# Split weights of the second MLP built once in the earlier stage and fetched from DRAM, in a chained attention and two-MLP kernel

## The chip, the cores and the metric

One core of a Trainium2 chip. The metric is the device time of one execution in microseconds (us), median of several runs.

## The reference

The kernel chains three layers for 4608 tokens of width 512, all in float32 (the `...` marks lines left out):

```python
p_packed = sm_attn(p, k, v)            # 32 packed queries per head
x = sm_attn(q, p_packed, p_packed)     # 8 batches, 8 heads, 576 x 64
...
g = x @ w_gate                         # gated MLP, d_ff = 1536
x = (g * (1.0 / (1.0 + np.exp(-g))) * (x @ w_val)) @ w_out
...
h = x @ w_in                           # ramp MLP, d_ff = 2048
g = np.where(h >= 1, h, np.where(h <= -1, 0.0, (h + 1) ** 2 / 4))
out = g @ w_out2
```

## The kernel before

TensorE works on float32 operands split into a rounded part and a remainder (`hi`, `lo`); each product is three matmuls: hi by hi, lo by hi, hi by lo (`three`, line 453). ScalarE makes the rounded part by a copy, GpSimd or VectorE the remainder by a subtraction.

One list of steps, written by the class `Order`, sets the order of work. Every engine walks the same list and carries out its part of each step, so each engine's queue is in the order of the list; semaphores join them.

**Rounds.** `round(r)`, for the 8 batches, runs the gated MLP of batch r in 24 slots. A slot is one `hidden` step (12 matmuls; ScalarE tanh, two VectorE operations) and, from slot 3 on, one `project` step (12 matmuls) of the tile three slots earlier; the last three projections of a round come after its last slot. On every second projection VectorE adds four banks to `x3`. Slots 1, 5, 9 and so on hold a `build` (16 matmuls into two PSUM banks), and behind it SyncE issues the gated weights of a later chunk (`load_w`), waiting for that build. `plan(r)` puts the attention of the next batch into the slots (none in the last round): `scores1` in slots 0 and 2, `soft1` (two maxima on VectorE, two exponentials on ScalarE) in slot 3, and so on. Four PSUM banks go round; `take(j)` waits until the user of the bank four places earlier in the list has freed it. A `hidden` step's banks are freed by its two VectorE operations.

**Ramp.** `ramp()` walks 48 pairs: 6 blocks of 768 tokens by 8 pairs of 128-wide slices of the 2048 hidden units. A pair is seven products by Strassen's scheme with the combinations of Winograd (P1 to P4; 7 x 6 matmuls of 384 columns into two banks), and four `unit` steps (36 matmuls of 512 columns) of the pair before. In the list of pair q the TensorE steps are P4 of q-1, P1, unit 0, P2, P6, unit 1, P5, P7, unit 2, P3, unit 3 (units of q-1; where q-1 starts a block, unit 0 comes behind P6). Between them ScalarE copies banks out (`keep`), VectorE adds (`sum`), and `first` and `second` make the ramp function: VectorE clips to -1..1, ScalarE squares, VectorE takes the maximum with the sum, ScalarE rounds it (`gh`), GpSimd subtracts (`gl`).

The weights of a pair need four sums of slices of `w_in` (`prep` step 0, VectorE, lines 851 to 857), rounded parts (steps 1 and 2, ScalarE) and remainders (steps 3 to 6, GpSimd). `prep` is done for every one of the 48 pairs, though only 8 pairs differ. In the last pair of a block the seven combinations of the next block's tokens are split too (`cut_x_hi`, ScalarE; `cut_x_lo`, VectorE, line 872). In the first block, `load_wo3` and `cut_wo3` fetch and split the second weight matrix; in the first pair of each later block, results of the block before are copied to `o_sb` and stored.

The list runs from the last projections straight into pair 0. Memory of the ramp lies over that of the rounds: `gated_done` holds the first users until the last projection and its additions are done.

Of the kernel before, what the change touches and what calls it, by code (L numbers as in the profile page):

```python
# [48 lines left out]
GR = 6  # L49
# [15 lines left out]
class Order:  # L65
# [68 lines left out]
    def plan(self, r):  # L134
# [5 lines left out]
        if x < B:  # L140
            for slot, name, g in ((0, "scores1", 0), (2, "scores1", 1), (3, "soft1", 0), (3, "soft1", 1),
# [35 lines left out]
    def round(self, r):  # L177
        at, waiting, unsent = self.plan(r), [], []
        banked = ("scores1", "soft1", "turn1", "recip1", "pack", "pack_T", "scores2", "back", "exp2", "norm2", "turn2")
        for slot in range(SLOTS):  # L180
            s = r * SLOTS + slot
            self.put("hidden", s, banks=(("silu", s + 1), ("y_ready", s + 1)))
# [15 lines left out]
        for s in waiting + [(r + 1) * SLOTS - 1]:  # L198
            self.project(s, unsent)
# [26 lines left out]
    def prep(self, q, *steps):  # L226
        if 0 < q < PAIRS:
            for k in steps:
                self.put("prep", q, k)

    def ramp(self):

        self.next_hi, self.next_lo, self.half_done = [], [], None
        for q in range(2):
            self.put("load_wo3", q)
        for q in range(PAIRS):
# [20 lines left out]
            self.prep(q + 1, 1)  # L257
            self.prep(q, 6)
            if q < NPAIR:
# [3 lines left out]
            if q:  # L263
                if (q - 1) % NPAIR == 0:
                    self.unit(q - 1, 0)
                self.unit(q - 1, 1)

# [6 lines left out]
            self.prep(q + 1, 2, 3)  # L274
            if q + 2 < PAIRS:
                self.put("load_w2", q + 2)
# [8 lines left out]
            self.prep(q + 1, 4)  # L285
# [21 lines left out]
def program(nc, qT, kT, v, pT, w_gate, w_val, w_out, w2_in, w2_out, out):  # L307
    x3_dram = nc.dram_tensor("x3_scratch", (P, KM, TOK), F32, kind="Internal").ap()
    order = Order()
    with ExitStack() as ctx, ExitStack() as gated_mem, ExitStack() as attention_mem:  # L310
# [28 lines left out]
        wi_mix, wi_lo = [[x] for x in sb_pair("wi_lo0", [P, 7, 2, P])]  # L339
# [17 lines left out]
        woh = sb("woh", [P, FT, DM], F32R, one)  # L357
        wo_raw, wol = sb_pair("wol", [P, FT, DM], one)
        g_hi, g_lo = ring("g_hi", 2, [P, KA, BANK], F32R, one), ring("g_lo", 2, [P, KA, BANK], F32R, one)
        a_hi = ring("a_hi", 2, [P, KA, S], F32R, one)  # L360
        a_raw, a_lo = ring_pair("a_lo", 2, [P, KA, S], one)
# [9 lines left out]
        total, clip = ([right(f"{name}{n}", [P, TT]) for n in range(2)] for name in ("total", "clip"))  # L371
# [4 lines left out]
        for tiles, x in zip((wi_mix, wi_lo), sb_pair("wi_lo1", [P, 7, 2, P])):  # L376
            tiles.append(x)
# [6 lines left out]
        acc2 = banks[2:]  # L384
# [24 lines left out]
        def gated_done(q):  # L409

            q.wait_ge("y_ready", B * SLOTS)
# [3 lines left out]
            for n in range(2):  # L415
# [10 lines left out]

        def x3_sent(q):
            for n in range(NX3):
                q.wait_ge(f"x3_{n}", 16 * len(range(n, B * HALVES, NX3)))
# [9 lines left out]
        def tensor(e):  # L439
# [18 lines left out]
            for name, *args, j in order.steps:  # L458
# [107 lines left out]
                elif name == "product":  # L566
# [3 lines left out]
                    q.wait_ge("wi_lo", 4 * n + (1, 1, 2, 2, 3, 3, 4)[c])  # L570
                    if product == "P1":
                        q.wait_ge("y_ready", B * SLOTS)
# [6 lines left out]
                    elif product == "P2":  # L579
                        q.wait_ge("y_ready", B * SLOTS)  # L580
# [7 lines left out]
                    ps = bank[0 if product in ("P1", "P6", "P7") else 1]  # L588
# [3 lines left out]
                elif name == "unit":  # L592
# [5 lines left out]
                    for c in range(JT):  # L598
                        m = JT * tokens + c
                        if i == 0 and k < 2:  # L600
                            q.wait_ge("x3_added", KM * B * NB * HALVES)
# [7 lines left out]
        def scalar(e):  # L609
            q = Queue(e, sems)  # L610
            for name, *args, j in order.steps:
# [73 lines left out]
                elif name == "prep" and args[1] in (1, 2):  # L685
                    n, k = args
                    hi = wi_hi[n % 2]
                    if n:
                        gated_done(q)
                    q.wait_ge("product", made(n - 2, "P4"))  # L690
                    q.wait_ge(f"wi_in{n % 2}", 32 * (n // 2 + 1))
                    if k == 1:
                        e.activation(hi[:, 0:2].rearrange("p c k f -> p (c k) f"), wi_raw[n % 2][:, 0], ACT.Copy
                                     ).then_inc(sems["wi_hi"], 1)
                        e.activation(hi[:, 2], wi_raw[n % 2][:, 1, 2:4], ACT.Copy).then_inc(sems["wi_hi"], 1)
                    else:
                        for c in (3, 5):
                            q.wait_ge("mixed_w", 4 * n + c - 1)
                            e.activation(hi[:, c:c + 2], wi_mix[n % 2][:, c:c + 2], ACT.Copy
                                         ).then_inc(sems["wi_hi"], 1)  # L700
# [9 lines left out]
                elif name == "keep":  # L710
                    n, c = args
                    product = ("P1", "P6", "P5", "P7")[c]
                    gated_done(q)
                    q.wait_ge("sum", 4 * n - (3, 1, 2, 0)[c])
                    q.wait_ge("product", made(n, product))
                    e.activation(kept[c][:, :], bank[1 if c == 2 else 0][:, 0:TT], ACT.Copy).then_inc(sems["kept"], 1)  # L716
                elif name == "first":
# [3 lines left out]
                    q.wait_ge("clip", t + 1)  # L721
                    e.activation(clip[t % 2][:, :], clip[t % 2][:, :], ACT.Square, bias=half[:, :], scale=0.5  # L722
                                 ).then_inc(sems["quad"], 1)
                elif name == "second":
                    n, k = args
                    t = 4 * n + k
                    if t >= GR:
# [3 lines left out]
                elif name == "cut_wo3":  # L731
                    n, c = args
                    f = pair(n)[c]
                    q.wait_ge(f"wo3_in{n % 4}", 32 * (n // 4 + 1))
# [14 lines left out]
        def vector(e):  # L749
            q = Queue(e, sems)  # L750
            e.memset(v_in[0:D, KT - 1, :], 0.0).then_inc(sems["const"], 1)
            for name, *args, j in order.steps:
# [91 lines left out]
                elif name == "prep" and args[1] == 0:  # L844
                    n, _ = args
                    s, raw = wi_mix[n % 2], wi_raw[n % 2]
                    if n:
                        gated_done(q)
                    q.wait_ge("product", made(n - 2, "P4"))
                    q.wait_ge(f"wi_in{n % 2}", 32 * (n // 2 + 1))  # L850
                    e.tensor_tensor(s[:, 3], raw[:, 1, 0:2], raw[:, 1, 2:4], ALU.add).then_inc(sems["mixed_w"], 1)
                    q.wait_ge("mixed_w", 4 * n + 1)
# [3 lines left out]
                    q.wait_ge("mixed_w", 4 * n + 2)  # L856
# [17 lines left out]
                elif name == "sum":  # L874
                    n, k = args
                    t = 4 * n + k
                    gated_done(q)
# [5 lines left out]
                    e.tensor_tensor(total[t % 2][:, :], bank[0 if k == 1 else 1][:, 0:TT], kept[(0, 2, 1, 3)[k]][:, :],  # L883
                                    ALU.add).then_inc(sems["sum"], 1)
                elif name == "first":
                    n, k = args
                    t = 4 * n + k
                    q.wait_ge("sum", t + 1)
                    e.tensor_scalar(clip[t % 2][:, :], total[t % 2][:, :], -1.0, 1.0, ALU.max, ALU.min  # L889
                                    ).then_inc(sems["clip"], 1)  # L890
                elif name == "second":
                    n, k = args
                    t = 4 * n + k
                    if t >= GR:
                        q.wait_ge("unit", used(t - GR))
                    q.wait_ge("quad", t + 1)
                    e.tensor_tensor(ramp_raw[t % GR][:, :], clip[t % 2][:, :], total[t % 2][:, :], ALU.max  # L897
                                    ).then_inc(sems["g"], 1)
# [18 lines left out]
        def gpsimd(e):  # L917
# [5 lines left out]
            for name, *args, j in order.steps:  # L923
# [24 lines left out]
                elif name == "prep" and args[1] > 2:  # L948
                    n, k = args
                    hi, lo, raw = wi_hi[n % 2].bitcast(F32), wi_lo[n % 2], wi_raw[n % 2]  # L950
                    if k == 3:
                        q.wait_ge("wi_hi", 4 * n + 1)
# [3 lines left out]
                    elif k < 6:  # L956
                        c = 2 * k - 5
                        q.wait_ge("wi_hi", 4 * n + k - 1)
                        e.tensor_tensor(lo[:, c:c + 2], wi_mix[n % 2][:, c:c + 2], hi[:, c:c + 2], ALU.subtract
                                        ).then_inc(sems["wi_lo"], 1)  # L960
                    else:
                        q.wait_ge("wi_hi", 4 * n + 2)
                        e.tensor_tensor(lo[:, 2], raw[:, 1, 2:4], hi[:, 2], ALU.subtract).then_inc(sems["wi_lo"], 1)
                elif name == "second":
# [12 lines left out]
        def sync(e):  # L977
            q = Queue(e, sems)
            for name, *args, j in order.steps:
# [35 lines left out]
                elif name == "load_w2":  # L1015
                    n, = args
                    q.wait_ge("wi_lo", 4 * (n - 1))
                    q.wait_ge("mixed_w", 4 * (n - 1))
                    for h in range(2):
                        f = pair(n)[h]  # L1020
                        e.dma_start(wi_raw[n % 2][:, h, :, :],
                                    w2_in[:, f * P:(f + 1) * P].rearrange("(k p) c -> p k c", p=P)
                                    ).then_inc(sems[f"wi_in{n % 2}"], 16)
# [68 lines left out]
```

## Time and profile before

| | |
|---|---|
| median of 3 runs | 1550.74 us (1549.94 to 1552.88) |
| the profiled execution, its own time | 1550.07 us |
| its span, first to last instruction | 1548.3 us |
| TensorE busy (PE) | 1501.0 us, 97% |
| VectorE (DVE), ScalarE (ACT), GpSimd (POOL) busy | 1047.6, 708.9, 670.6 us |
| mean granted clock of TensorE | 0.994 |
| moved by DMA | 141.75 MB, mean 92 GB/s |

A busy time is the union of an engine's instructions. The rounds take the first 764 us, the ramp the rest.

### The profile page before, as it was taken

The page shows a single profiled execution, that of the slowest core. Times are in us where ns is not written, and L with a number is a line of the kernel's source. Part 1 is how long each engine was busy: PE and PEld are TensorE (multiplying, and loading weights), DVE is VectorE, ACT ScalarE, POOL GpSimd, SP SyncE. Part 2 cuts the span into 40 slices and gives each one's busy share as a digit, 9 for nine tenths or more (in the row PEclk, how much of TensorE's full clock was granted, in tenths as well). Part 3 has the DMA queues.
Part 4 walks back from the last instruction along what each step waited for, and adds up shares of the span by engine and source line. Part 5 has one row for each costly group of instructions (what it writes and reads, how often), then busy time and mean ns, then how long its engine had stood idle before and what let it go on. Part 6 is the DMA issues. An engine that isn't in the chain of part 4 may idle for free.

```text
span 1548.3 us, 27316 instructions
## 1 busy us (share of the span) xinstructions
PE 1501.0 (97%) x10520; PEld 1344.6 (87%) x10520; DVE 1047.6 (68%) x1935; ACT 708.9 (46%) x1529; POOL 670.6 (43%) x641
## 2 busy tenths in 40 slices
PE   5999999999999999999999989999999999999999
PEld 3899898989899898899888879888988988998987
DVE  3565665756556565657677787786787778778674
ACT  3533333333433333334355655565555455456544
POOL 1532232312213232233266656555655655655554
PEclk8999999999999999999999999999999999999999
DMA  9524343334432432232232130122103013112101
GB/s 323 172 87 145 118 131 102 111 128 134 143 119 87 145 112 87 81 115 96 87 108 55 41 108 29 42 68 77 34 28 123 28 41 107 30 41 69 41 28 41
DMA packets 151489, 141.75 MB, mean 92 GB/s; under 512 B 9536, under 2 KB 138560, under 8 KB 151360
## 3 DMA queue, kind: packets, MB, share of 16 engines
q1 hardware_dynamic: 151360, 140.01, 27.8%
q8 instruction: 84, 1.38, 0.4%
q14 instruction: 45, 0.37, 0.1%
HBM read 121.11 MB, written 18.87 MB: 90 GB/s over the span
## 4 chain that ended last, share of the span: by engine, by line
PE 82%; DVE 9%; ACT 4%; issue 2%; POOL 1%; DMA 1%; SPq 0%; DVEq 0%; ACTq 0%
PE bank L453 75%; PE bank L537 3%; DVE total L883 2%; DVE xl L872 1%; DVE g3l_raw L897 1%; DVE clip L889 1%; ACT g3h L730 1%; DVE wi_lo_raw L857 1%; PE bank L487 1%; PE bank L467 1%; ACT kept L716 1%; DVE g_lo L811 1%; PE bank L476 1%; PE bank L504 1%; ACT clip L722 1%
## 5 line engine op out<-in xcount | busy, mean ns | idle before, releaser
L946 POOL TENSOR_TENSOR yl<-yl_raw,yh 128x288 fp32r<-128x288 f32 x192 | 154.7, 806 | 464.6 <-ACT yh L684 464.6
L968 POOL TENSOR_TENSOR g3l<-g3l_raw,g3h 128x384 fp32r<-128x384 f32 x192 | 206.5, 1076 | 317.5 <-ACT g3h L730 317.5
L453 PE MATMUL bank<-xh,wi_hi 128*128 128x384 f32 x672 | 229.5, 342 | 22.5 <-DVE total L883 16.4
L453 PE MATMUL bank<-yh,woh 128*128 128x288 f32 x768 | 238.6, 311 | 0.0
L679 ACT ACTIVATE yl_raw<-bank 128x288 f32<-128x288 f32 x192 | 78.8, 410 | 339.9 <-PE bank L453 339.9
L453 PE MATMUL bank<-a_hi,g_hi 128*128 128x288 f32 x768 | 229.1, 298 | 0.0
L453 PE MATMUL bank<-xl,wi_hi 128*128 128x384 f32 x672 | 227.0, 338 | 0.0
L453 PE MATMUL bank<-a_hi,g_lo 128*128 128x288 f32 x768 | 226.8, 295 | 0.0
L453 PE MATMUL bank<-a_lo,g_hi 128*128 128x288 f32 x768 | 226.7, 295 | 0.0
L453 PE MATMUL bank<-xh,wi_lo 128*128 128x384 f32 x672 | 226.5, 337 | 0.0
L453 PE MATMUL bank<-wo3h,g3l 128*128 128x512 f32 x576 | 226.5, 393 | 0.0
L453 PE MATMUL bank<-yl,woh 128*128 128x288 f32 x768 | 226.3, 295 | 0.0
L883 DVE TENSOR_TENSOR total<-bank,kept 128x384 f32<-128x384 f32 x192 | 106.1, 553 | 177.3 <-ACT kept L716 134.1
L453 PE MATMUL bank<-yh,wol 128*128 128x288 f32 x768 | 226.0, 294 | 0.0
L453 PE MATMUL bank<-wo3h,g3h 128*128 128x512 f32 x576 | 226.0, 392 | 0.0
L453 PE MATMUL bank<-wo3l,g3h 128*128 128x512 f32 x576 | 225.1, 391 | 0.0
L817 DVE SCALAR_TENSOR_TENSOR yl_raw<-yl_raw,bank 128x288 f32<-128x288 f32 x192 | 86.8, 452 | 181.2 <-ACT yl_raw L679 180.9
L722 ACT ACTIVATE clip<-clip,half 128x384 f32<-128x384 f32 x192 | 118.2, 616 | 199.3 <-DVE clip L889 199.3
L453 PEld LDWEIGHTS bank<-yh,woh 128*128 128x128 f32 x768 | 144.2, 188 | 39.9 <-POOL yl L946 30.2
L453 PEld LDWEIGHTS bank<-xh,wi_hi 128*128 128x128 f32 x672 | 126.5, 188 | 40.8 <-issue 23.7
L897 DVE TENSOR_TENSOR g3l_raw<-clip,total 128x384 f32<-128x384 f32 x192 | 159.0, 828 | 0.3 <-ACT clip L722 0.3
L453 PEld LDWEIGHTS bank<-a_hi,g_hi 128*128 128x128 f32 x768 | 144.8, 188 | 13.2 <-DVE yl_raw L817 12.7
(87 smaller groups left out, 2990.8 us busy)
## 6 DMA issues: line engine op xcount, KB each, us to landing
w_raw<-w_gate SPq DMA_DIRECT2D x48, 512.0 KB, 3.6
w_raw<-w_val SPq DMA_DIRECT2D x48, 512.0 KB, 4.6
wi_raw<-w_in SPq DMA_DIRECT2D x96, 256.0 KB, 3.2
k_in<-kT SPq DMA_DIRECT2D x16, 576.0 KB, 5.6
q_in<-qT SPq DMA_DIRECT2D x16, 576.0 KB, 7.1
x_scratch<-x SPq DMA_DIRECT2D x16, 576.0 KB, 3.4
out<-o_sb SPq DMA_DIRECT2D x36, 256.0 KB, 2.3
v_in<-v_rows SPq DMA_DIRECT2D x8, 1024.0 KB, 7.3
```

What stands on the lines that cost most here:

```text
L453: done = e.matmul(out, a, b, start=first and c == 0, stop=last and c == n - 1, skip_group_check=again)
L467: done = e.matmul(ps[par][t * M:(t + 1) * M, 0:HALF], p_in[x % 2][rows, t, :], k_in[rows, t, h * HALF:(h + 1) * HALF], start=True, stop=True)
L476: done = e.transpose(ps[:, n * P:(n + 1) * P], w1[par][:, at:at + P], ident[:, :])
L487: done = e.matmul(ps[t * M:(t + 1) * M, par * D:par * D + D], wT[par][:, kt, t * M:(t + 1) * M], v_in[:, kt, head * D:head * D + D], start ...
L537: done = e.matmul(ps[par][t * M:(t + 1) * M, :], pp[x % 2][rows, t, :], w[rows, t, :], start=True, stop=True)
L679: e.activation(y[s % YH][:, :], bank[j % NBANK][:, 0:HALF], ACT.Tanh, scale=0.5).then_inc(sems["tanh"], 1)
L722: e.activation(clip[t % 2][:, :], clip[t % 2][:, :], ACT.Square, bias=half[:, :], scale=0.5).then_inc(sems["quad"], 1)
L817: e.scalar_tensor_tensor(yy[:, :], yy[:, :], 1.0, bank[j % NBANK][:, 0:HALF], ALU.add, ALU.mult).then_inc(sems["silu"], 1)
L883: e.tensor_tensor(total[t % 2][:, :], bank[0 if k == 1 else 1][:, 0:TT], kept[(0, 2, 1, 3)[k]][:, :], ALU.add).then_inc(sems["sum"], 1)
L897: e.tensor_tensor(ramp_raw[t % GR][:, :], clip[t % 2][:, :], total[t % 2][:, :], ALU.max).then_inc(sems["g"], 1)
L946: e.tensor_tensor(yl[s % YH][:, :], y[s % YH][:, :], yh[s % YH][:, :].bitcast(F32), ALU.subtract).then_inc(sems["yl"], 1)
L968: e.tensor_tensor(gl[t % GR][:, :], ramp_raw[t % GR][:, :], gh[t % GR][:, :].bitcast(F32), ALU.subtract).then_inc(sems["gl"], 1)
```

## The change

The pair weights are prepared once. `prep` leaves the ramp; round i prepares pair i+1 (round 7 pair 0, by the index modulo 8) in one set of tiles, and SyncE stores both parts to a DRAM scratch (`store_w2`). In the ramp GpSimd issues two DMAs of 896 KB per pair (`load_wi`) into two alternating sets of tiles; pair 0 uses what round 7 left. The last three projections move behind P1, P6 and P7 of pair 0, so the loads and cuts of `wo3` start behind them. Tiles are laid out so that a new wait, `early_done`, lets some users start before the last projections end. The ramp function is made without the VectorE clip: ScalarE takes relu(h/2 + 1/2) and squares it, VectorE takes min with 1 and max with h in one operation.

```diff
-            at[2].append(("load_w2", 0))
-            at[4].append(("load_w2", 1))
-            for k in range(7):
-                at[5 + 2 * k].append(("prep", 0, k))
...
+        at[1].append(("load_w2", r))
+        for k, slot in enumerate((2, 4, 5, 7, 9, 11, 13) if r else (10, 11, 12, 13, 15, 19, 21)):
+            at[slot].append(("prep", r, k))
+        at[15 if r else 23].append(("store_w2", r))
...
+        waiting.append((r + 1) * SLOTS - 1)
+        if r == B - 1:
+            self.left, self.unsent = waiting, unsent
+            return
...
+        self.put("load_wi", 1)
         for q in range(PAIRS):
...
-            self.prep(q + 1, 0)
-            self.prep(q, 5)
-            if q + 2 < NPAIR:
+            if 0 < q and q + 2 < NPAIR:
                 self.put("load_wo3", q + 2)
-            if q and (q - 1) % NPAIR:
+            if q == 0:
+                self.project(self.left[0], self.unsent)
+            elif (q - 1) % NPAIR:
                 self.unit(q - 1, 0)
...
             self.passes(q, 0)
-            self.prep(q + 1, 1)
-            self.prep(q, 6)
-            if q < NPAIR:
+            if 0 < q < PAIRS - 1:
+                self.put("load_wi", q + 1)
+            if 0 < q < NPAIR:
                 self.put("cut_wo3", q, 0)
...
+            else:
+                self.project(self.left[2], self.unsent)
+                for n in self.unsent:
+                    self.put("send_x3", B - 1, n)
+                for n in range(3):
+                    self.put("load_wo3", n)
...
             self.passes(q, 2)
-            self.prep(q + 1, 4)
+            if q == 0:
+                self.put("cut_wo3", q, 0)
             if q < NPAIR:
                 self.put("cut_wo3", q, 1)
...
-                    q.wait_ge("wi_lo", 4 * n + (1, 1, 2, 2, 3, 3, 4)[c])
+                    if n == 0:
+                        q.wait_ge("wi_lo", 4 * NPAIR)
+                    else:
+                        q.wait_ge(f"wi_q{n % 2}", 32 * ((n + 1) // 2))
...
-                    q.wait_ge("clip", t + 1)
-                    e.activation(clip[t % 2][:, :], clip[t % 2][:, :], ACT.Square, bias=half[:, :], scale=0.5
-                                 ).then_inc(sems["quad"], 1)
+                    q.wait_ge("g", t - 1)
+                    q.wait_ge("sum", t + 1)
+                    e.activation(root[t % 2][:, :], total[t % 2][:, :], ACT.Relu, bias=half[:, :], scale=0.5
+                                 ).then_inc(sems["root"], 1)
+                    q.wait_ge("root", t + 1)
+                    e.activation(root[t % 2][:, :], root[t % 2][:, :], ACT.Square).then_inc(sems["quad"], 1)
...
+                elif name == "load_wi":
+                    n, = args
+                    early_done(q)
+                    q.wait_ge("wi_out", 32 * NPAIR)
+                    if n > 1:
+                        q.wait_ge("product", made(n - 2, "P4"))
+                    for part, tile in enumerate((wi_hi[n % 2], wi_lo[n % 2])):
+                        e.dma_start(tile[:, :, :, :], w2_dram[pair(n)[0], part].bitcast(F32R)
+                                    ).then_inc(sems[f"wi_q{n % 2}"], 16)
```

## Rows read from the trace of the kernel before

**Rows 1.** Windows: start:end, length, busy time (instructions) by engine, clock, DMA share, GB/s.

```profile
321.00:414.00 93.00, 92.61 (x854) 83.82 (x853) 56.54 (x134) 34.69 (x87) 24.80 (x29) 1.00 0.38 123
...
850.00:915.00 65.00, 59.00 (x289) 51.13 (x288) 51.81 (x75) 39.72 (x79) 39.98 (x34) 1.00 0.18 57
```

**Rows 2.** Chain that ended last, in order of time: start, length, what; the ramp.

```profile
779.25 27.27 PE bank L453 x135
...
913.71 96.27 PE bank L453 x477
...
1428.93 113.16 PE bank L453 x558
```

**Rows 3.** Groups by line and shape: busy us, mean ns | idle before, releaser.

```profile
L897 DVE TENSOR_TENSOR g3l_raw<-clip,total 128x384 f32<-128x384 f32 x192 | 159.0, 828 | 0.3 <-ACT clip L722 0.3
...
L959 POOL TENSOR_TENSOR wi_lo<-wi_lo_raw,wi_hi 128x512 fp32r<-128x512 f32 x96 | 144.0, 1500 | 0.0
L889 DVE TENSOR_SCALAR clip<-total 128x384 f32<-128x384 f32 x192 | 142.7, 743 | 6.6
...
L872 DVE TENSOR_TENSOR xl<-xl_raw,xh 128x768 fp32r<-128x768 f32 x42 | 47.8, 1157 | 0.0
```

**Rows 4.** Timeline of SyncE's DMA issues in rounds 4 and 7: start, length, what.

```profile
409.75 0.37 SPq L1008 DMA_DIRECT2D w_raw<-w_gate  x1
...
685.96 0.37 SPq L1008 DMA_DIRECT2D w_raw<-w_gate  x1
...
686.92 3.28 SPq L1021 DMA_DIRECT2D wi_raw<-w_in  x4
```

**Rows 5.** Tile wi_raw in round 7 (684 to 700 us): landing after issue.

```profile
DMA to landing us min/median/max: 5.3/6.1/6.9
```

**Rows 6.** Timeline of VectorE in round 7: first and last operation of prep step 0.

```profile
698.57 0.41 DVE L851 TENSOR_TENSOR wi_lo_raw<-wi_raw 128x256 f32<-128x256 f32 x1
...
699.69 0.42 DVE L857 TENSOR_TENSOR wi_lo_raw<-wi_raw,wi_lo_raw 128x256 f32<-128x256 f32 x1
```

**Rows 7.** Timelines of VectorE, ScalarE and TensorE in round 4, slots 3 to 5.

```profile
414.64 0.45 DVE L821 SCALAR_TENSOR_TENSOR yl_raw<-yl_raw,bank 128x288 f32<-128x288 f32 x1
...
417.60 0.39 ACT L679 ACTIVATE yl_raw<-bank 128x288 f32<-128x288 f32 x1
...
418.58 0.45 DVE L821 SCALAR_TENSOR_TENSOR yl_raw<-yl_raw,bank 128x288 f32<-128x288 f32 x1
...
420.63 1.09 PE L537 MATMUL bank<-w_raw,pp 64*32 64x512 f32 x16
```

**Rows 8.** Timelines of ScalarE, GpSimd and TensorE in one pair of the ramp.

```profile
948.49 0.49 ACT L716 ACTIVATE kept<-bank 128x384 f32<-128x384 f32 x1 [1.72 <-PE bank L453]
949.84 0.62 ACT L722 ACTIVATE clip<-clip,half 128x384 f32<-128x384 f32 x1 [0.86 <-DVE clip L889]
950.37 0.53 ACT L730 ACTIVATE g3h<-g3l_raw 128x384 fp32r<-128x384 f32 x1
...
950.97 1.02 POOL L968 TENSOR_TENSOR g3l<-g3l_raw,g3h 128x384 fp32r<-128x384 f32 x1 [1.38 <-ACT g3h L730]
...
958.63 0.34 PE L453 MATMUL bank<-xh,wi_hi 128*128 128x384 f32 x1
```

**Rows 9.** DMA issues in round 4 (409 to 411 us): KB each, us to landing.

```profile
w_raw<-w_gate SPq DMA_DIRECT2D x1, 512.0 KB, 3.4
w_raw<-w_val SPq DMA_DIRECT2D x1, 512.0 KB, 4.4
```

**Rows 10.** Chain that ended last, between last projection and ramp.

```profile
764.54 0.52 SPq L1059
765.23 0.50 SPq L1047
765.77 4.43 DMA wo3l_raw<-w_out
```

**Rows 11.** Windows: busy time by engine and clock, as rows 1, behind the gap.

```profile
774.00:778.00 4.00, 3.82 (x12) 3.05 (x12) 2.89 (x3) 2.36 (x5) 2.95 (x3) 0.57 0.37 125
```

More of the change, by code:

```diff
@@ L266, in ramp @@
                 self.unit(q - 1, 1)
+            else:
+                self.project(self.left[1], self.unsent)
             self.product(q, "P5")
@@ L356, in program @@
         w_raw = ring("w_raw", 2, [P, NP, 2, BC], F32, one)
[L357 to L361, printed above, removed]
+        g_hi, g_lo, a_hi, a_raw, a_lo = [], [], [], [], []
+        for n in range(2):
+            g_hi.append(sb(f"g_hi{n}", [P, KA, BANK], F32R, one))
+            g_lo.append(sb(f"g_lo{n}", [P, KA, BANK], F32R, one))
+            a_hi.append(sb(f"a_hi{n}", [P, KA, S], F32R, one))
+            for tiles, x in zip((a_raw, a_lo), sb_pair(f"a_lo{n}", [P, KA, S], one)):
+                tiles.append(x)
+            if n == 0:
+                woh = sb("woh", [P, FT, DM], F32R, one)
+                wo_raw, wol = sb_pair("wol", [P, FT, DM], one)
         yh = ring("yh", YH, [P, HALF], F32R, one)
@@ L370, in program @@
         kept = [right(f"kept{n}", [P, TT]) for n in range(4)]
-        total, clip = ([right(f"{name}{n}", [P, TT]) for n in range(2)] for name in ("total", "clip"))
+        total, root = ([right(f"{name}{n}", [P, TT]) for n in range(2)] for name in ("total", "root"))
         x_raw, xl = [[x] for x in right_pair("xl0", [P, 7, 2, TT])]
@@ L383, in program @@
             tiles.append(x)
-        acc2 = banks[2:]
+        last = order.last_banks % NBANK
+        sums = bank[(last + 2) % NBANK], bank[(last + 3) % NBANK]
+        acc2 = [bank[last], bank[last + 1], *acc]
         def pair(q):
@@ L414, in gated_done, with early_done, x3_sent @@
             q.wait_ge("x3_added", KM * B * NB * HALVES)
-            for n in range(2):
+        def early_done(q):
+            attention_done(q)
+            q.wait_ge("built", B * NB)
+            q.wait_ge("gate_val", 2 * PERCHUNK * (B * NB - 1))
+            x3_sent(q, 0, 1)
+        def x3_sent(q, *slots):
+            for n in slots:
                 q.wait_ge(f"x3_{n}", 16 * (B * HALVES // NX3))
@@ L882, in vector @@
                     q.wait_ge("g", t - 1)
-                    e.tensor_tensor(total[t % 2][:, :], bank[0 if k == 1 else 1][:, 0:TT], kept[(0, 2, 1, 3)[k]][:, :],
+                    e.tensor_tensor(total[t % 2][:, :], sums[k != 1][:, 0:TT], kept[(0, 2, 1, 3)[k]][:, :],
                                     ALU.add).then_inc(sems["sum"], 1)
[L885 to L890, printed above, removed]
                 elif name == "second":
@@ L896, in vector @@
                     q.wait_ge("quad", t + 1)
-                    e.tensor_tensor(ramp_raw[t % GR][:, :], clip[t % 2][:, :], total[t % 2][:, :], ALU.max
-                                    ).then_inc(sems["g"], 1)
+                    e.scalar_tensor_tensor(ramp_raw[t % GR][:, :], root[t % 2][:, :], 1.0, total[t % 2][:, :], ALU.min,
+                                           ALU.max).then_inc(sems["g"], 1)
                 elif name == "cut_wo3" and args[1]:
@@ L1015, in sync @@
                 elif name == "load_w2":
-                    n, = args
-                    q.wait_ge("wi_lo", 4 * (n - 1))
-                    q.wait_ge("mixed_w", 4 * (n - 1))
+                    i, = args
+                    q.wait_ge("wi_lo", 4 * (i - 1))
+                    q.wait_ge("mixed_w", 4 * (i - 1))
                     for h in range(2):
-                        f = pair(n)[h]
-                        e.dma_start(wi_raw[n % 2][:, h, :, :],
+                        f = pair(i + 1)[h]
+                        e.dma_start(wi_raw[i % 2][:, h, :, :],
                                     w2_in[:, f * P:(f + 1) * P].rearrange("(k p) c -> p k c", p=P)
-                                    ).then_inc(sems[f"wi_in{n % 2}"], 16)
+                                    ).then_inc(sems[f"wi_in{i % 2}"], 16)
+                elif name == "store_w2":
+                    i, = args
+                    q.wait_ge("wi_hi", 4 * (i + 1))
+                    q.wait_ge("wi_lo", 4 * (i + 1))
+                    for part, tile in enumerate((wi_hi[0], wi_lo[0])):
+                        e.dma_start(w2_dram[pair(i + 1)[0], part], tile.bitcast(F32)[:, :, :, :]
+                                    ).then_inc(sems["wi_out"], 16)
                 elif name == "load_x":
```

86 lines of the change are left out of this document (39 added, 47 removed), and 4 rows, old and new, of the table SEMS.

## The prediction

> **What bounds the kernel now.** I read the windows by stage first, since a share over the whole span hides where TensorE waits. In a round it is busy 92.61 of 93 us while VectorE has 56.54, ScalarE 34.69 and GpSimd 24.80 [rows 1]: the rounds can hardly gain, but a longer wait on another engine can cost there. In the ramp it is different: in the window around the first change of block TensorE is busy 59.00 of 65 us [rows 1].
>
> The chain of waits, in order of time, gives the size. Inside a block it is an unbroken run of matmuls: 477 in 96.27 us [rows 2]. A pair has 78 (42 and 36), so a pair takes 96.27 x 78 / 477 = 15.74 us and eight take 125.9. From 779.25 to 913.71 eight pairs took 134.5 us, 8.5 too many; from 913.71 to 1428.93, four times eight, 128.8 each, 2.9 too many [rows 2]. So 8.5 + 4 x 2.9 = 20.1 us of the ramp are stalls, all near the change of block. That is the most the ramp can give back, whatever is freed on the other engines. Before 779.25 lies one more stall, at the entry, treated below.
>
> **Ramp: work removed.** Per pair VectorE loses four clips of 743 ns and four preparation operations, and four maxima of 828 ns become one combined operation of like shape. GpSimd loses two subtractions of 1500 ns and two smaller ones [rows 3]. The maxima take 0.55 us when nothing collides; the mean of 828 ns shows collisions with GpSimd's subtractions, so I price the combined operation at 0.55 to 0.83. At a block's end seven `xl` operations of 1157 ns [rows 3] come on top. Of a quarter of a pair there (15.74 / 4 = 3.94 us) VectorE then needs a sum and a maximum, about 0.55 each, and two `xl`, 2.3: 3.4 us, where the clip (0.74) and a quarter of the preparation (1.54 uncontended [rows 6], 0.4) put it at 4.5. It fits again, narrowly, so I leave 2 us of stalls (bounds 0 and 5): **-18.2 us**. ScalarE changes four squares and the four roundings of weights for four relu and four squares, at 0.62 each [rows 8]; even around the block's end it is busy only 39.72 of 65 us [rows 1] and stays out.
>
> A rule of the Trainium skill agrees on the mechanism (SBUF, State Buffer, section "Who interferes with whom": a VectorE instruction with two SBUF inputs and a GpSimd one that reads SBUF exclude each other). By it alone the maxima fall to 0.55 us each and all 20.1 us come back, 1.9 more than I take; no run here shows a combined operation on the pair of inputs.
>
> **Rounds: a new wait.** Preparation, once per round 1.54 us on VectorE when uncontended [rows 6] and, on GpSimd, two subtractions of 1.5 us and two smaller ones [rows 3], is small beside the free time [rows 1]. What matters is where step 0 stands and for what it waits. SyncE issues `load_w2` right behind `load_w` in slot 1, and `load_w` waits for that slot's `build`: in round 4 its first issue is at 409.75 [rows 4]. VectorE's step 0 stands in slot 2. The same row of issues exists in round 7 before: `w_gate` at 685.96, `wi_raw` from 686.92 [rows 4], landing 5.3 to 6.9 us after issue [rows 5]. The first of a pair thus lands at 692.2, the second about 6.1 behind 687.5, at 693.6: 6.3 and 7.6 us behind `w_gate`. Now there are two of these DMAs behind it, not four; I take 7.2. In round 4 VectorE so waits until 409.75 + 7.2 = 416.95, with slot 3's two silu operations and `soft1` queued behind.
>
> Who waits for those? The second silu operation of slot 3 now ends at 415.09 (414.64 + 0.45) and that of slot 4 at 419.03, 3.94 later: between them `soft1` runs on VectorE and ScalarE, and slot 4's tanh stands behind its exponentials at 417.60 [rows 7]. That chain moves as a whole: 416.95 + 1.54 + 2 x 0.45 + 3.94 = 423.3. The `build` of slot 5 needs slot 4's banks, and starts at 420.63 now [rows 7]. The stall is 2.7 us, 1.8 to 3.1 by the two landings; six rounds have `soft1`: 16.2. In round 7, without it, 0 to 2.7; I take 1.3. Round 0 has step 0 in slot 10, long after the landing: 0. Steps on ScalarE and GpSimd come after the data, and a projection runs three slots behind its tile: 0, and at worst a subtraction of 1.5 us [rows 3] behind which one `yl` waits. **+17.5 us**, bounds 11 and 24; below it nothing unless the landing is wrong.
>
> **Entry into the ramp.** Moving three projections between the first products fills the present waits, but the `wo3` chain moves with them. Today the last additions end at 764.54 and `wo3` has landed at 765.77 + 4.43 = 770.20, 5.7 us later [rows 10]. Five products now stand ahead of the last projection, of 1.05 us each (15.74 us shared over a pair's columns: 6 x 384 of 42 x 384 + 36 x 512), so those additions end near 769.8, and `wo3` lands near 775.5. Both cuts (0.6 each on ScalarE) and one subtraction on VectorE (1.2) stand in the queues ahead of the last `sum` of pair 0, on which P2 of pair 1 waits: 775.5 + 1.2 + 1.2 + 0.6 = 778.5, against 779.25 now [rows 2]. A gain of some 1 us; the longer single wait could lower the clock, which was granted at 0.57, near the lower of its two levels (1.2 and 2.4 GHz), in the 4 us behind today's waits [rows 11]. Only 12 matmuls, of which 4 us holds 22 at 0.175, ran there: 1.8 us lost. **0**, bounds -2 and +2.
>
> **Fetch per pair.** The two parts are 1792 KB. Their issue on GpSimd stands behind `gl` of the pair before, which comes behind ScalarE's copy of P6 (done 948.98), relu and square (0.62 each), then `gh`; GpSimd started 0.60 us behind `gh` and took 1.02 [rows 8]: 948.98 + 1.24 + 0.60 + 1.02 = 951.8. P1 of the next pair starts at 958.63 [rows 8]: 6.8 us are left. The trace has no DMA from GpSimd. The nearest rows: 512 KB land in 3.4 us, and 512 KB more, issued 0.4 later, in 4.4 [rows 9], so 1.4 us per 512 KB; 1792 KB are 3.4 + 2.5 x 1.4 = 6.9. That is 0.1 us late, times 46 pairs: **+4.6 us**. From below 0. From above: in round 7 four DMAs of 256 KB and two of 512 KB, 2 MB, landed by 695.4 (688.5 + 6.9), 9.5 us after the first issue [rows 4, 5]; less 2.0 of fixed time, 7.5 / 2048 x 1792 + 2.0 = 8.6, which is 1.8 late, 83 us. I take the former, being the larger rows. In the first pair of later blocks, six stores of 256 KB run beside the fetch: up to 2 us each time, 1 taken: **+5 us** for five, bounds 0 and 10.
>
> The Trainium skill has a price for this path (DMA: Bandwidth & Descriptors, section "Anatomy of one DMA — SWDGE (gpsimd) path": 2.0 us and bytes over 436 GB/s). It makes an estimate of 6.2 us for both, and the fetch would cost nothing; the case below without fetch terms is that one. No run here shows it yet.
>
> **Sum**, against the profiled execution's own 1550.07 us (span 1548.3, 0.7 below the runs' median): 1550.07 - 18.2 + 17.5 + 0 + 4.6 + 5 = 1559.0, so **1559 us**, slower by 0.6%. About 0.2%, 3.1 us, is what a measurement of this kernel can tell from no change.
>
> **The rivals.**
> - *The rounds hide the wait* (other side). It decides if `wi_raw` lands by 414.2 in round 4's time, 4.5 us behind `w_gate`, or if the `build` has that much slack. For it: `w_val` alone lands at 414.6 [rows 4, 9], and VectorE has over a third of a round free. Against it: the landings in round 7. Then 1550.07 - 18.2 + 9.6 = 1541.5, faster; down to 1532 without the fetch terms. Chance 0.27.
> - *The fetch is hidden*, the rounds' wait is not: 1550.07 - 18.2 + 17.5 = 1549.4, no change. For it: 0.1 us is less than my reading of the times; against it, the issue path is unpriced by any row. Chance 0.10.
> - *The fetch is late by a whole step*: by the rows of round 7 it costs 83 us, half of that is 41, and the ramp ends at 1595 (1637 at the bound). TensorE then waits at P1 in every pair. For it: a path no row shows, two DMAs one behind the other; against it, large rows. Chance 0.15.
>
> **How the numbers follow.** The forecast has 0.48, with its own range 1550 to 1575 from the bounds of the rounds (11 to 24) and the stores. From below, the first rival reaches to 1536; from above, half of the last reaches past 1592. The range 1536 to 1592 leaves out some 2 in 10. Faster: the first rival and a sliver of the forecast, 0.29. Same: the second and the forecast's low edge, 0.13. Slower: the rest, 0.58.
>
> **What would show it.** Rounds: in rounds 1 to 6 VectorE idles ahead of `prep` step 0 for the DMA of `wi_raw`, and the `build` of slot 5 waits about 2.7 us for VectorE; no idle time there proves the step wrong. Ramp: blocks of eight pairs near 126 us, `sum` no longer the releaser at their ends. Fetch: waits of P1 for the DMA, none or about 0.1 us in the middle of a block, 1 to 2 in its first pair. Entry: P2 of pair 1 waits some 5 us behind the `wo3` cuts. A P1 that waits 1 us or more in every pair, or rounds of unchanged length, makes the total wrong.

## The result, and the profile after

The changed kernel takes **1568.66 us** (median of 4 runs, 1567.52 to 1570.57), the kernel before, run beside it, 1550.73 us (4 runs, 1549.94 to 1552.88): a ratio of 1.0115, 95% interval 1.0097 to 1.0132. It is slower, inside the stated range, by 17.9 us where 8.3 were forecast. The profiled execution took 1569.29 us, with a span of 1567.5 us.

The page's busy times after, with the share of the span and the instructions:

```profile
PE 1507.3 (96%) x10520; PEld 1348.9 (86%) x10520; DVE 745.7 (48%) x1583; ACT 726.1 (46%) x1561; POOL 509.9 (33%) x575
```

VectorE lost 302 us of work and GpSimd 161, and TensorE's idle time still grew from 47 to 60 us. Where TensorE waits after, in the view of waits (in total, times, longest):

```profile
PE bank L556 <- DVE yl_raw L842: 15.6, 6, 2.7
PE bank L472 <- DVE total L906: 9.2, 7, 5.4
...
PE bank L472 <- DMA wi_lo<-w_scratch: 6.8, 10, 1.2
...
PE bank L472 <- DVE yl_raw L842: 3.6, 4, 1.1
```

The first and the last row are new waits in the rounds, the third is the fetch. Of the second, 6.4 us are the entry, and five waits of about 0.55 us, one at each change of block, are all that `sum` still causes there.

The starts of TensorE's instructions cut the span into five stretches (us). "Rounds" ends at the last matmul of the last `hidden` step, "entry" at P2 of pair 1, "blocks" at P2 of pair 41, which is five blocks of eight pairs; "rest" is the last block and its stores. The kernels a to i are the experiments below.

| | start to round 1 | rounds 1 to 7 | entry | blocks | rest | span |
|---|---|---|---|---|---|---|
| before | 127.48 | 629.88 | 21.88 | 648.01 | 121.03 | 1548.3 |
| after | 127.99 | 653.88 | 21.77 | 641.55 | 122.31 | 1567.5 |
| a early load | 128.94 | 629.76 | 21.77 | 641.15 | 122.41 | 1544.0 |
| b late step 0 | 128.00 | 629.72 | 21.76 | 642.19 | 122.81 | 1544.5 |
| c no fetch | 128.11 | 629.71 | 21.75 | 630.29 | 120.64 | 1530.5 |
| d early fetch | 126.65 | 629.71 | 21.91 | 626.94 | 120.93 | 1526.1 |
| e d + late cuts | 127.87 | 629.76 | 16.19 | 627.07 | 120.93 | 1521.8 |
| f d, move undone | 126.48 | 629.76 | 19.54 | 626.15 | 120.93 | 1522.9 |
| g d, old ramp function | 128.01 | 629.76 | 22.18 | 628.37 | 120.76 | 1529.1 |
| h f + late cuts | 127.02 | 629.66 | 16.50 | 627.04 | 120.93 | 1521.2 |
| i fetch alone | 128.38 | 661.76 | 21.83 | 626.66 | 120.93 | 1559.6 |

The first stretch differs by some 2 us between these executions. So a difference of a microsecond or two is read from the stretches, and from the totals only where they were timed in rounds.

**The rounds' wait**, in the chain that ended last, after, in round 3 (start, length, what):

```profile
326.98 0.37 SPq L1035
...
328.49 5.76 DMA wi_raw<-w_in
...
334.34 0.44 DVE wi_lo_raw L874
...
335.89 0.38 DVE yl_raw L842
...
339.74 0.47 DVE yl_raw L842
340.21 0.65 issue
340.86 1.87 PE bank L556 x16
```

`w_gate` is issued at 326.98, the second `wi_raw` lands at 334.25, `prep` step 0 starts at 334.34. The two silu operations of slots 3 and 4 stand behind it, 3.85 us apart (335.89 and 339.74), and the `build` of slot 5 starts behind the second: the way the prediction traced in [rows 7]. One thing it did not have is here too: the `build` takes 1.87 us, not 1.09, at a lower granted clock. Windows after (columns as in [rows 1]), around the gap in round 3 and behind the one in round 4:

```profile
333.00:337.00 4.00, 3.99 (x31) 3.77 (x30) 2.52 (x7) 0.00 (x0) 0.00 (x0) 1.00 0.91 305
337.00:341.00 4.00, 1.30 (x17) 1.10 (x24) 2.60 (x7) 3.30 (x9) 0.80 (x1) 1.00 0.01 5
341.00:345.00 4.00, 4.00 (x27) 2.39 (x20) 3.33 (x8) 2.62 (x6) 0.80 (x1) 0.57 0.26 74
...
441.00:445.00 4.00, 4.00 (x33) 4.00 (x32) 2.74 (x8) 1.67 (x5) 0.80 (x1) 1.00 0.54 162
```

TensorE is busy 1.30 of 4 us in the gap, and in the next 4 us the granted clock is 0.57, near the lower of the two levels (1.2 of 2.4 GHz), with 27 matmuls where 33 run at 1.00. In round 4 the gap ahead of the `build` is 2.4 us, against 2.7 here, and the clock stays at 1.00. It fell in one other round, the second (0.68 and 0.89 in the 8 us behind the gap).

**The fetch** after: the landings of the second part, `wi_lo`, from 800 to 1560 us, in the view of that tile.

```profile
DMA to landing us min/median/max: 6.2/6.6/9.2
```

One fetch of these, that of pair 44, in the timeline of GpSimd (start, length):

```profile
1483.98 0.57 POOL L989 DMA_DIRECT2D wi_hi<-w_scratch  x1
1484.55 0.54 POOL L989 DMA_DIRECT2D wi_lo<-w_scratch  x1
```

And the P1 that uses it, in TensorE's timeline; the brackets hold the idle time before and what ended it.

```profile
1492.34 0.44 PE L472 MATMUL bank<-xh,wi_hi 128*128 128x384 f32 x1 [1.01 <-DMA wi_lo<-w_scratch]
```

From the first issue to the landing of both parts that is 0.57 + 6.6 = 7.2 us as a rule, and here 0.57 + 7.74 = 8.3: P1 waits 1.0 us. Ten P1 of 46 wait like that, by up to 1.2 us, six of them in the middle of a block, and 36 of the 46 start within 0.2 us of the landing, so there is hardly any room.

The five waits for `sum` hang on the fetch too. At a change of block VectorE copies results to `o_sb`, a copy waits until the store before has read the tile, and the next `sum` stands behind the copy. VectorE after, in total, and at the second change of block:

```profile
DVE o_sb L932 <- DMA out<-o_sb: 16.5, 6, 3.9
```

```profile
1059.53 0.69 DVE L932 COPY o_sb<-bank 128x512 f32<-128x512 f32 x1 [3.20 <-DMA out<-o_sb]
1060.14 0.55 DVE L906 TENSOR_TENSOR total<-bank,kept 128x384 f32<-128x384 f32 x1
```

P2 then starts at 1060.74, 0.52 us late. The six stores there land 4.2 us after their issues in the median, beside a fetch issued at 1050.92 for which P1 waits until 1058.90. In c, which has no fetch, they take 2.2 us; in d, where the fetch goes out earlier, the first five take 2.0 us. In both, no copy waits for a store at a change of block.

### The profile page after: what moved, and what is told of

It reads as the page before. It is cut to its first block, busy times and chain, and to the rows that moved or that the text cites. A ratio compares the mean times of both kernels' runs of the same rounds, so it can differ in the third digit from the quotient of the medians.

```text
span 1567.5 us, 26590 instructions
## 1 busy us (share of the span) xinstructions
PE 1507.3 (96%) x10520; PEld 1348.9 (86%) x10520; DVE 745.7 (48%) x1583; ACT 726.1 (46%) x1561; POOL 509.9 (33%) x575
## 3 DMA queue, kind: packets, MB, share of 16 engines
q0 software_dynamic: 13536, 86.25, 15.6%
## 4 chain that ended last, share of the span: by engine, by line
PE 84%; DMA 8%; DVE 3%; ACT 2%; issue 1%; SPq 1%; POOL 1%; DVEq 0%; ACTq 0%
PE bank L472 77%; DMA wi_lo<-w_scratch 3%; PE bank L556 3%; DMA wi_raw<-w_in 3%; DMA out<-o_sb 2%; PE bank L523 1%; PE bank L506 1%; PE bank L495 1%; PE bank L544 1%; PE bank L533 1%; SPq L1035 0%; ACT w L645 0%; POOL g3l L995 0%; PE bank L486 0%; DVE yl_raw L842 0%
## 5 line engine op out<-in xcount | busy, mean ns | idle before, releaser
L995 POOL TENSOR_TENSOR g3l<-g3l_raw,g3h 128x384 fp32r<-128x384 f32 x192 | 200.4, 1044 | 512.2 <-ACT g3h L754 512.2
L472 PE MATMUL bank<-xh,wi_hi 128*128 128x384 f32 x672 | 230.3, 343 | 16.2 <-DVE total L906 9.2
L736 ACT ACTIVATE kept<-bank 128x384 f32<-128x384 f32 x192 | 93.9, 490 | 257.3 <-PE bank L472 257.3
L472 PEld LDWEIGHTS bank<-a_hi,g_hi 128*128 128x128 f32 x768 | 145.0, 189 | 18.0 <-DVE yl_raw L842 17.5
L743 ACT ACTIVATE root<-total,half 128x384 f32<-128x384 f32 x192 | 117.6, 613 | 74.1 <-DVE total L906 74.1
```

The lines of the kernel that those rows point to most:

```text
L472: done = e.matmul(out, a, b, start=first and c == 0, stop=last and c == n - 1, skip_group_check=again)
L736: e.activation(kept[c][:, :], sums[c == 2][:, 0:TT], ACT.Copy).then_inc(sems["kept"], 1)
L743: e.activation(root[t % 2][:, :], total[t % 2][:, :], ACT.Relu, bias=half[:, :], scale=0.5).then_inc(sems["root"], 1)
L995: e.tensor_tensor(gl[t % GR][:, :], ramp_raw[t % GR][:, :], gh[t % GR][:, :].bitcast(F32), ALU.subtract).then_inc(sems["gl"], 1)
```

## The experiments

Every kernel is the changed one with the edit shown. The runs of before on the same chip took 1549.07 us (a to d), 1550.58 us (e to g) and 1550.26 us (h, i) in the median.

**a. The load of the next round's slices goes out in slot 17 of the round before**; nothing else moves.

```diff
-        at[1].append(("load_w2", r))
+        if r == 0:
+            at[1].append(("load_w2", r))
+        if r + 1 < B:
+            at[17].append(("load_w2", r + 1))
```

> Only the place of the weights' load changes: SyncE issues load_w2 of the next round in slot 17 of the round before, so that it has landed long before VectorE's step 0 in slot 2, which stays. If VectorE's wait for that DMA is what the rounds lost (24.5 us up to the last hidden step), rounds 1 to 6 fall from 94.8 to 97.8 us back to 92.3 to 93.0, and the total to 1545 to 1549 us. If it is the work itself in a crowded slot (1.5 us on VectorE, and the subtractions and copies on the other two), or the stores' traffic, the rounds keep 2 us or more each and the total stays above 1560.

Measured: 1545.08 us (7 runs), ratio 0.9969 (0.9958 to 0.9980). The rounds are back at 629.76 us, and everything behind them is as after. Its window over round 3:

```profile
321.00:413.00 92.00, 91.89 (x847) 83.06 (x847) 57.67 (x138) 36.22 (x88) 28.98 (x33) 1.00 0.45 146
```

TensorE is busy 91.89 of 92 us, as in [rows 1], although the preparation is there and the DMA share is 0.45 against 0.38. So the whole loss of the rounds came from the time of that one load.

**b. The load stays in slot 1, step 0 waits until slot 6.**

```diff
-        for k, slot in enumerate((2, 4, 5, 7, 9, 11, 13) if r else
+        for k, slot in enumerate((6, 6, 7, 8, 9, 11, 13) if r else
```

> The load stays behind load_w in slot 1; steps 0 and 1 move to slot 6, step 2 to slot 7 and step 3 to slot 8 in rounds 1 to 7. If the wait is the cause, the rounds recover as with the early load, total 1545 to 1551. If the place of the load in SyncE's queue costs by itself (later loads pushed back), or the work does, the total stays above 1558.

Measured: 1546.26 us (one run), rounds 629.72 us. The transfer goes out at the same place as after and takes as long (5.3 to 7.5 us to the landing of the second part, after 5.2 to 6.7), and it costs nothing: not the landing is the fault, but an in-order engine that waits for it with the silu operations queued behind.

**c. As a, without the fetch**: `load_wi` is left out, and all 48 pairs use the weights of pair 0.

```diff
-        self.put("load_wi", 1)
...
-            if 0 < q < PAIRS - 1:
-                self.put("load_wi", q + 1)
...
-                    three(ps[:, 0:TT], [(wi_hi[n % 2][:, w, k, :], wi_lo[n % 2][:, w, k, :], xh[:, x, k, :],
+                    three(ps[:, 0:TT], [(wi_hi[0][:, w, k, :], wi_lo[0][:, w, k, :], xh[:, x, k, :],
```

> The early load, and load_wi left out: all 48 pairs use the weights of pair 0, so the output is another one; everything else is there, the preparation and the stores of the rounds too. Against the early load alone: if the fetch costs what the waits of P1 show (6.8 us), or somewhat more through the clock and the queue, the ramp falls by 6 to 10 us. If the blocks' ends are still held by VectorE, by 0 to 3 us.

Measured: 1532.28 us (one run), 12.8 us under a, more than either expected number. Direct waits of P1 for the fetch are 6.0 us in a; blocks and rest together shrink by 12.6. What goes besides are the five short waits of P2 for `sum` at the changes of block, 2.4 us in a; the rest isn't in the view of waits.

**d. As a, and the fetch is issued before P1 instead of behind P6**: right behind the last ramp function of the pair before, when P4 has released the tiles.

```diff
             if q:
                 self.passes(q - 1, 3)
+            if 0 < q < PAIRS - 1:
+                self.put("load_wi", q + 1)
...
             self.passes(q, 0)
-            if 0 < q < PAIRS - 1:
-                self.put("load_wi", q + 1)
```

> The early load, and load_wi put behind P4 of the pair before in the list, so that GpSimd issues it some 6 us earlier in each pair; GpSimd waits there for P4, which holds the subtractions behind it. If the fetch is late for want of time, its waits go and the ramp falls by 5 to 8 us against the early load alone, total 1538 to 1543. If GpSimd's subtractions become late behind the wait, TensorE waits for them at the unit steps and the gain is under 2 us or a loss.

Measured: **1527.92 us** (4 runs), ratio 0.9865 (0.9849 to 0.9882). It is the better of the expected outcomes, and 10 us below its number. GpSimd's issues for pair 11 in its timeline:

```profile
920.49 0.57 POOL L992 DMA_DIRECT2D wi_hi<-w_scratch  x1
921.05 0.54 POOL L992 DMA_DIRECT2D wi_lo<-w_scratch  x1
```

P1 of the pair that uses it starts at 935.74, 15.3 us later, so a landing may come 8 us late. Windows of 500 us in the ramp, the same stretch after and in d:

```profile
900.00:1400.00 500.00, 494.90 (x2452) 441.08 (x2451) 179.44 (x309) 276.11 (x544) 165.40 (x189) 1.00 0.40 140
```

```profile
900.00:1400.00 500.00, 500.00 (x2499) 450.93 (x2498) 181.59 (x313) 280.54 (x554) 167.94 (x192) 1.00 0.41 143
```

The DMA share is the same; only the waits are gone. Against c, which fetches nothing, d is even 3 us faster, and the starts of P1 show where. From P1 to P1, pairs 11 to 14 take 15.58, 15.72, 15.58 and 15.72 us in d, and within 0.01 us the same in before; in c each takes 15.71 or 15.72. The faster pairs are those that read the second set of weight tiles, and c reads the first set in all 48 pairs. From pair 2 on these pairs make up 3.15 of the 3.18 us. So c makes the time without a fetch some 3 us too long, and d gives the better price of the fetch. Why the second set is faster isn't shown.

**e. As d, and both cuts of the first `wo3` slices stand behind the last `sum` of pair 0.**

```diff
             if q:
                 self.passes(q - 1, 3)
+            if q == 1:
+                self.put("cut_wo3", 0, 0)
+                self.put("cut_wo3", 0, 1)
...
-            if q == 0:
-                self.put("cut_wo3", q, 0)
-            if q < NPAIR:
+            if 0 < q < NPAIR:
                 self.put("cut_wo3", q, 1)
```

> Early load of the combinations' sources and early fetch as in the run before, and both cuts of the first wo3 slices moved behind the last sum of pair 0, into pair 1. If the one wait left at the entry into the ramp (5.6 us ahead of P2 of pair 1, TensorE for VectorE's total) comes from the cuts that stand ahead of that sum in VectorE's and ScalarE's queues, it falls to 1 us or less and the time goes from 1527.9 to 1521 to 1524 us. If the wait comes from wo3's own landing by another way (the first unit needs it), the wait only moves to the first unit of pair 0 and the time stays within 1 us of 1527.9.

Measured: 1524.51 us (4 runs), ratio 0.9833 (0.9818 to 0.9848). The entry falls from 21.91 to 16.19 us: the 5.6 us wait at P2 of pair 1 is gone, as the first theory has it. A new one of 2.4 us stands ahead of the first `unit`, as the second has it, and yet the blocks are no longer than in d. For in d the clock was low behind the long wait, in its window of 6 us:

```profile
779.00:785.00 6.00, 6.00 (x21) 5.50 (x21) 1.02 (x2) 3.28 (x7) 1.45 (x2) 0.63 1.00 355
```

Behind the 2.4 us wait in e, which ends at 778.43, 6 us have 31 matmuls instead of 21, at full clock:

```profile
780.00:786.00 6.00, 6.00 (x31) 5.33 (x30) 0.58 (x2) 2.44 (x5) 2.26 (x2) 1.00 1.05 396
```

The short wait cost its own length, the long one more.

**f. As d, with the three projections and the loads of `wo3` back ahead of pair 0.**

```diff
-            self.left, self.unsent = waiting, unsent
+            for s in waiting:
+                self.project(s, unsent)
+            for n in unsent:
+                self.put("send_x3", r, n)
             return
...
         self.put("load_wi", 1)
+        for n in range(3):
+            self.put("load_wo3", n)
...
```

What is left out at the end takes the projections and loads out of pair 0.

> As the early load and early fetch, with the three moved projections put back ahead of the ramp and the loads of wo3 ahead of pair 0 again. My prediction priced the move at 0 (between -2 and +2): then 1526 to 1530 us. The rival, that filling the waits at the entry was worth what TensorE idled there, says 1533 to 1536 us; the rival that the longer single wait costs more than the several short ones says 1522 to 1525.

Measured: 1525.41 us (4 runs), ratio 0.9839 (0.9824 to 0.9853): faster than d, so the move, with the cuts where they are, costs. The waits of TensorE for `sum` in f, both at the entry:

```profile
PE bank L470 <- DVE total L904: 4.0, 2, 2.9
```

In d they are 6.6 us, the longest 5.6. From the last `hidden` step to the end f needs 766.6 us and d 769.8: 3.2 us less, the second rival's side.

**g. As d, with the old ramp function**: clip, square, maximum.

```diff
-                    e.activation(root[t % 2][:, :], total[t % 2][:, :], ACT.Relu, bias=half[:, :], scale=0.5
-                                 ).then_inc(sems["root"], 1)
...
-                    e.activation(root[t % 2][:, :], root[t % 2][:, :], ACT.Square).then_inc(sems["quad"], 1)
+                    e.activation(root[t % 2][:, :], root[t % 2][:, :], ACT.Square, bias=half[:, :], scale=0.5
+                                 ).then_inc(sems["quad"], 1)
...
+                    e.tensor_scalar(root[t % 2][:, :], total[t % 2][:, :], -1.0, 1.0, ALU.max, ALU.min
...
-                    e.scalar_tensor_tensor(ramp_raw[t % GR][:, :], root[t % 2][:, :], 1.0, total[t % 2][:, :], ALU.min,
-                                           ALU.max).then_inc(sems["g"], 1)
+                    e.tensor_tensor(ramp_raw[t % GR][:, :], root[t % 2][:, :], total[t % 2][:, :], ALU.max
+                                    ).then_inc(sems["g"], 1)
```

> As the early load and early fetch, with the old ramp function: VectorE clips, ScalarE squares, VectorE takes the maximum, so one VectorE operation of 0.55 to 0.74 us more per quarter of a pair and one ScalarE operation fewer. My prediction's count at a block's end (3.4 us without the clip, 4.1 with it and without the preparation, against 3.94 us for a quarter) says that the block's end stalls a little: 1 to 2 us per block, 1533 to 1538. The rival, that taking the preparation away from VectorE and GpSimd was enough, says no change: 1526 to 1530.

Measured: 1530.52 us (4 runs), ratio 0.9872 (0.9855 to 0.9888), against 0.9865 for d. By the stretches it is 1.5 us behind d from the last `hidden` step on, 0.3 us for each block: next to nothing, close to the rival. VectorE's groups in g, the maximum and the clip:

```profile
L920 DVE TENSOR_TENSOR g3l_raw<-root,total 128x384 f32<-128x384 f32 x192 | 105.4, 549 | 0.3 <-ACT root L745 0.3
...
L912 DVE TENSOR_SCALAR root<-total 128x384 f32<-128x384 f32 x192 | 75.4, 392 | 6.7
```

The same two operations took 828 and 743 ns in [rows 3]. With the preparation out of the ramp they are 0.63 us per quarter of a pair shorter, and fit.

**h. As f, with the cuts placed as in e.**

> Early load, early fetch, the projections back ahead of the ramp, and the cuts of the first wo3 slices behind the last sum of pair 0. Putting the projections back left a wait of 2.9 us ahead of P2 of pair 1; there wo3 lands at 772.4 us and the first unit would start near 772.5 + 3 products of 1.05 us = 775.7, so cut (1.15 us) and subtraction (1.6 us) end about when the unit wants them: the wait should go and the time be 2 to 3 us under the run with the projections put back, 1522 to 1524 us on the chip where before takes 1550.6. The rival, that the wait only moves to the first unit, says 1525 to 1526.

Measured: **1523.07 us** (5 runs), ratio **0.9826** (0.9810 to 0.9842), the lowest ratio of all, where the first theory has it (the intervals of e and f overlap with it). The entry is 3.0 us shorter than in f, and the first block 0.9 longer, where the first `unit` now waits, in the chain of h:

```profile
771.02 2.34 PE bank L471 x12
...
774.84 0.52 ACT g3h L753
775.36 0.07 issue
775.43 1.00 POOL g3l L994
776.44 1.31 issue
777.75 2.32 PE bank L471 x9
```

It stands behind the remainder of the first ramp function (`gl`, 775.43). What the chain calls 1.31 us of issue is the remainder of the first `wo3` slice, in GpSimd's timeline:

```profile
776.39 1.26 POOL L1000 TENSOR_TENSOR wo3l<-wo3l_raw,wo3h 128x512 fp32r<-128x512 f32 x1
```

It ends at 777.65, and the `unit`, which needs it, starts at 777.75. From the last `hidden` step to the end h needs 764.5 us and e, with the projections moved, 764.2. So the move itself costs nothing; the 3.2 us of f are what it costs to have the cuts of the later `wo3` ahead of a `sum`.

**i. The changed kernel with the edit of d alone**; the rounds keep their wait.

> The change as it was with the fetch alone issued earlier; the rounds keep their wait for wi_raw. If the two costs are independent, this saves what the early fetch saved on top of the early load (1545.1 - 1527.9 = 17.2 us): 1551.5 us, within 0.2% of before. If part of that saving came only because the rounds were free of their wait, it stays above 1554.

Measured: 1556.58 us (5 runs, 1555.96 to 1561.37), ratio 1.0046 (1.0030 to 1.0061). By the total that is the second outcome, but the stretches of the profiled execution say that the two costs are independent: from the last `hidden` step to the end i needs 769.4 us, as d does (769.8), where after needs 785.6. It is the rounds that are longer, 661.76 us against 653.88 after. The profiled execution, at 1561.37 us the longest of the five, shows where, in windows of round 1:

```profile
147.00:151.00 4.00, 2.68 (x19) 1.05 (x20) 3.18 (x8) 2.59 (x8) 1.59 (x2) 0.57 0.00 0
151.00:155.00 4.00, 4.00 (x21) 4.00 (x20) 1.29 (x2) 1.68 (x4) 0.00 (x0) 0.58 0.80 266
155.00:159.00 4.00, 4.00 (x33) 4.00 (x33) 2.75 (x8) 1.50 (x5) 0.81 (x1) 1.00 0.00 0
```

The waits are those of after (15.5 us ahead of the `build`, 3.5 ahead of `hidden`), but here the clock is low for 8 us from the gap on. How much of this the other four runs have isn't shown; their mean granted clock is 0.989 to 0.992, here 0.986.

## Why the prediction was right in sign and short in size

- **Ramp stalls: right, and some 3 us too cautious.** Forecast -18.2 us. With a fetch that is never late (d), blocks and rest are 21.2 us under before (769.04 to 747.87). That is above the 20.1 us that I took for the most: a pair in the middle of a block takes 15.65 us from P1 to P1, not 15.74. A page of the Trainium skill was weighed there (SBUF — State Buffer, section "Who interferes with whom"): by its rule all 20.1 us should return. d bears it out better than my 2 us of remaining stalls: no wait for `sum` is left at a block's end, and the combined operation, here VectorE's group after, takes 586 ns in the mean, where I priced 0.55 to 0.83:

```profile
L914 DVE SCALAR_TENSOR_TENSOR g3l_raw<-root,total 128x384 f32<-128x384 f32 x192 | 112.6, 586 | 0.8 <-ACT root L746 0.8
```

- **The reason within that term: partly wrong.** I counted the clip as needed to fit a quarter of a pair. g shows that taking the preparation away was nearly enough: without it the clip and the maximum are no longer stretched.
- **Rounds: the failed step, mis-sized.** Forecast +17.5 (bounds 11 and 24), measured +24.0 in rounds 1 to 7. Its core was right: six waits of the `build` of 2.4 to 2.7 us, 15.6 in all against 16.2, and 1.0 in round 7 against 1.3. Missing were 2.6 us of waits one slot earlier, in rounds 1, 2 and 5, where step 0 started 7.9 to 8.5 us behind `w_gate` and not 7.2, and 4.8 us that are not idle time (24.0 less 19.2). The granted clock behind the gaps of rounds 2 and 3 makes up 3.4 us of these (0.68, 0.89 and 0.57 over 4 us each); the rest isn't traced. In i this part is 12.9 us with the same waits. The entry's sentence weighed the clock [rows 11]; the rounds' put it at nothing without a reason.
- **Fetch: the other failed step, too small, for a wrong reason.** Forecast 4.6 + 5 us; by d 16.0 (by c 12.9, some 3 too few). The middle was met: 6.9 us of landing estimated, 7.2 measured, and P1 does start at about the moment of landing. But I priced the mean lateness, 0.1 us on each of 46 pairs. The cost lies in the spread: landings of 7.5 to 9.7 us in about a third of the pairs, of which ten hold up P1, 6.8 us in all. At the changes of block I let the stores delay the fetch; the fetch delays the stores too, and P2 waits another 2.8 us for them by way of VectorE. From P1 to P1, the two pairs at each change take 8.2 us more after than in d, where I had 5, and the other pairs 7.7, where I had 4.6. The page of the Trainium skill quoted there (DMA: Bandwidth & Descriptors, section "Anatomy of one DMA — SWDGE (gpsimd) path") gave an estimate of 6.2 us; the trace has 7.2 in the median, and the measurement decides.
- **Entry: right against before, wrong as a price of the move.** Forecast 0, P2 waiting some 5 us behind the cuts; measured -0.1 us, a wait of 5.4 us for `sum` behind the landing of `wo3`. But f shows that with the preparation gone the entry would have been 2.4 us shorter without the move, and the end 3.2 earlier.
- **The rival of the other side** (the rounds hide the wait, 1541.5 us) is what a and b brought about: 1545 and 1546 us.

Together, by d: -21.2 + 24.0 + 16.0 + 0.4 (start and entry) = 19.2 us, the difference of the spans. The forecast had 8.9; of the 10.3 us that were missing, 6.5 are the rounds' and 6.4 the fetch's, and the ramp gave back 3.0 more than forecast.

## What to carry to other kernels

A load and the first instruction that needs it belong apart by more than the landing time, or the instruction behind everything that TensorE waits for: on an in-order queue a step of 1.5 us held up TensorE by 2.4 to 2.7 us each time, and moving either end gave 24 us back. A prefetch that lands on time in the mean is late by the spread of its landings, so give it a whole stage of room: the same bytes, issued 8 us earlier, cost nothing. Ask as well which other transfers it runs beside, and who waits for those. A kernel that leaves work out to price it can change something else with it, as c did with its one set of tiles. Work taken off an engine is worth what it stalled in its stage (21 us of 463 removed here), and it shows only when the new waits are gone: moving two DMA issues took the change from +1.15% to -1.35% (d).

## What the runs showed of the hardware

- The same gap of 2.4 to 2.7 us ahead of the `build` was followed by a granted clock of 0.57 for 4 us in round 3 after, by 1.00 in round 4, and by 0.57 and 0.58 for 8 us in round 1 of i. So the price of a stall of this length isn't fixed: 19 us of idle time came with 4.8 us of further loss in one execution and 12.9 in another.
- An issue of a DMA on GpSimd takes 0.54 to 0.57 us of its queue, and two DMAs of 896 KB, one behind the other, land 4.9 and 6.6 us after their issues in the median, the latter from 6.2 to 9.2 us.
- Six stores of 256 KB beside such a fetch land 4.2 us after their issues in the median (after, 1053.5 to 1061 us), and 2.2 us without it (c).
- In the middle of a block, a pair that reads the second set of weight tiles takes 15.58 us, one that reads the first 15.72 (d, pairs 11 to 14; before likewise).
